# Softmax sums on GpSimd: two accumulators side by side, additions of 1152 columns, all nine key tiles in each half

**Profile.** How to read it: one execution, slowest core, us unless ns; L and a number is a source line. 1 busy time by engine, 2 the same in 40 slices (tenths; PEclk the granted TensorE clock), 3 DMA queues, 4 the chain that set the end, 5 groups by cost and what they waited for, 6 DMA issues and landing times.

```text
span 872.9 us, 18002 instructions
## 1 busy us (share of the span) xinstructions
PE 854.0 (98%) x7348; PEld 718.6 (82%) x7348; DVE 519.1 (59%) x746; ACT 416.7 (48%) x872; POOL 373.8 (43%) x255
## 2 busy tenths in 40 slices
PE   5999999999999999999999999999999999999997
PEld 4677777777777777779999999999999999999733
DVE  5788888888788888847644444434333433443423
ACT  3677777777777676674423323223232322332303
POOL 3989999999999999992000000000000000000000
PEclk9999999999999999999999999999999999999999
DMA  7112222422243221035202002000000000576998
GB/s 255 57 57 83 83 83 85 119 84 83 85 138 100 70 66 43 2 123 175 92 2 73 1 1 97 1 1 1 1 1 1 1 2 1 217 243 221 305 374 305
DMA packets 55763, 81.36 MB, mean 93 GB/s; under 512 B 7296, under 2 KB 41344, under 8 KB 55680
## 3 DMA queue, kind: packets, MB, share of 16 engines
q1 hardware_dynamic: 55680, 80.20, 28.1%
HBM read 75.33 MB, written 4.87 MB: 92 GB/s over the span
## 4 chain that ended last, share of the span: by engine, by line
PE 93%; DVE 4%; issue 1%; DMA 1%; ACT 1%; SPq 0%; ACTq 0%; DVEq 0%
PE psum L737 16%; PE psum L806 8%; PE psum L807 8%; PE psum L788 8%; PE psum L789 8%; PE psum L808 8%; PE psum L790 8%; PE psum L676 4%; PE psum L716 4%; PE psum L719 3%; PE psum L721 3%; PE psum L723 3%; DVE mx L1289 2%; PE psum L959 2%; PE psum L936 2%; PE psum L630 1%
## 5 line engine op out<-in xcount | busy, mean ns | idle before, releaser
L1074 ACT ACTIVATE pt<-psum 128x576 f32<-128x576 f32 x288 | 166.6, 654 | 39.4 <-PE psum L724 33.6
L1289 DVE TENSOR_REDUCE mx<-psum 128x2 f32<-128x1024 f32 x128 | 153.2, 1218 | 46.2 <-PE psum L677 45.9
L737 PE MATMUL psum<-pt,vs 128*64 128x288 f32 x1152 | 147.6, 409 | 0.9 <-ACT pt L1074 0.5
L1489 DVE TENSOR_SCALAR gf<-gf 128x384 f32<-128x384 f32 x96 | 35.0, 364 | 179.0 <-ACT gf L1207 179.0
L1207 ACT ACTIVATE gf<-psum 128x384 f32<-128x384 f32 x96 | 47.2, 492 | 193.2 <-PE psum L790 192.6
L806 PE MATMUL psum<-gh,W 128*128 128x384 f32 x384 | 131.6, 343 | 0.0
L737 PEld LDWEIGHTS psum<-pt,vs 128*64 128x64 f32 x1152 | 80.0, 137 | 62.0 <-issue 6.9
L807 PE MATMUL psum<-gl,W 128*128 128x384 f32 x384 | 128.4, 334 | 0.0
L808 PE MATMUL psum<-gh,W 128*128 128x384 f32 x384 | 128.4, 334 | 0.0
L788 PE MATMUL psum<-xh,W 128*128 128x384 f32 x384 | 128.4, 334 | 0.0
L790 PE MATMUL psum<-xh,W 128*128 128x384 f32 x384 | 128.3, 334 | 0.0
(11 more groups left out here) (171 smaller groups left out, 1981.1 us busy)
## 6 DMA issues: line engine op xcount, KB each, us to landing
ring<-in_w SPq DMA_DIRECT2D x62, 512.0 KB, 5.9
vs<-in_v SPq DMA_DIRECT2D x16, 576.0 KB, 5.0
kraw<-in_kT SPq DMA_DIRECT2D x15, 576.0 KB, 3.8
qraw<-in_qT SPq DMA_DIRECT2D x15, 576.0 KB, 4.0
out<-ob SPq DMA_DIRECT2D x18, 256.0 KB, 3.0
wst<-in_w_in SPq DMA_DIRECT2D x16, 256.0 KB, 2.8
wst<-in_w_out SPq DMA_DIRECT2D x16, 256.0 KB, 3.1
wst<-inverse_out SPq DMA_DIRECT2D x6, 288.0 KB, 4.5
```

What stands on the lines that cost most here:

```text
L737: ins = mm(psum[64 * s:64 * s + 64, o_bank(h), 0:HALF], vs[:, p % NB, s, kt * D:(kt + 1) * D], pt[:, slot_in_pt(i), s, :], start=(kt == 0) ...
L1074: act.activation(pt[:, slot_in_pt(i), :, :], t_pair(h, kt)[:, :, 0:HALF], ACT.Exp, scale=SCALE).then_inc(s_exp, 1)
L1289: dve.tensor_reduce(mx[:, b, u // 2, :, u % 2], unit_pair(unit), AX.X, ALU.max).then_inc(s_red, 1)
```

**Timings so far.**

- time, median of 3 runs: 875.38 us (873.9 to 876.23)
- profiled execution: its own time, its span: 874.74 us, 872.9 us
- TensorE busy (matmuls): 854.0 us, 98% of the span
- VectorE, ScalarE busy: 519.1 us, 416.7 us
- GpSimd busy: 373.8 us, 43%, all of it before 400 us
- granted TensorE clock, mean: 0.998
- chain that ended last: PE 93%, DVE 4%, issue 1%, DMA 1%, ACT 1%

**Computes.**

```python
def _attn_ref(q, k, v):                        # (4, 8, 1152, 64)
    q_pool = q.reshape(B, H, S // 2, 2, D).mean(axis=3)
    scores = scale * np.matmul(q_pool, k.transpose(0, 1, 3, 2))
    scores = scores - np.max(scores, axis=-1, keepdims=True)
    attn = np.exp(scores)
    attn = attn / (np.sum(attn, axis=-1, keepdims=True) + 1e-09)
    return np.matmul(attn, v)
# then h = x @ w_in; elu(h) @ w_out; then the soft mixture (logits, two softmaxes, experts with relu)
```

**Modification.** The two accumulators lie side by side, so one addition of 1152 columns takes two neighbouring slots of `pt`: tiles (0,1)+(2,3), then (4,5), (6,7), then tile 8 alone, and the two accumulators are added. Where a pair would run over the end of the 14 slots, it is done as two additions. All nine tiles are now added in each half, the last included. The remainder of the keys is one subtraction of 1152 columns. The accumulators are in other buffers, with the waits that go with it.

```diff
--- before.py
+++ after.py
@@ -88,8 +88,8 @@
 
     x = sb("x", [P, NCH, PB, CH])
 
+    acc_early, = overlay(("acc_early", [P, 2, 2, 2, HALF], F32))
     xh = sb("xh", [P, PB, CH], F32R)
-    acc2_early, = overlay(("acc2_early", [P, 2, HALF], F32))
     xl = sb("xl", [P, PB, CH], F32R)
     W_EARLY = 5
     NBATCH = NP // PB
@@ -290,23 +290,39 @@
 
     ROW_BLOCKS = (slice(0, 5), slice(0, 5), slice(0, 4), slice(0, 4))
 
-    ADDED_AT = (1, 1, 2, 2, 3, 4, 5, 6, 7)
+    def slot_in_pt(i):
+
+        return (i + 1) % NPT
+
+    def additions(h):
+
+        steps = []
+        for tiles in ((0, 1, 2, 3), (4, 5), (6, 7)):
+            if any(slot_in_pt(KT * h + kt) == NPT - 1 for kt in tiles[::2]):
+                steps += [tiles[0::2], tiles[1::2]]
+            else:
+                steps.append(tiles)
+        return steps + [(KT - 1,), ()]
+
+    def added_before(h):
+        return sum(len(additions(n)) for n in range(h))
+
+    def added_at(h, kt):
+
+        return next(n for n, tiles in enumerate(additions(h)) if kt in tiles) + 1
+
+    def both_sums(h):
+
+        if h < NH - 3:
+            return acc_early[:, h % 2, :, :, :]
+        if h == NH - 3:
+            return acc[:, :, :, :]
+        if h == NH - 2:
+            return qraw[:, :, :].rearrange("p e (s n) -> p e s n", s=2)
+        return vs[:, (NP - 3) % NB, :, :].rearrange("p e (s n) -> p e s n", s=2)
 
     NORMALIZED_AT = {11: ((0, 0, 2),), 13: ((0, 2, 3),), 15: ((0, 3, 4),), 19: ((1, 0, 2),), 21: ((1, 2, 4),),
                      23: ((2, 0, 2),), 25: ((2, 2, 3),), 27: ((2, 3, 4), (3, 0, 1)), 29: ((3, 1, 4),)}
-
-    def slot_in_pt(i):
-
-        return (i + 1) % NPT
-
-    def additions(h):
-        return 4 if h == NH - 1 else 7 + h % 2
-
-    def added_before(h):
-        return 7 * h + h // 2
-
-    def second_acc(h):
-        return acc2_early[:, :, :] if h < NH - 2 else qraw[:, 0, :].rearrange("p (s n) -> p s n", s=2)
 
     def g(n):
         return gf[:, n % NG, :]
@@ -623,17 +639,10 @@
 
         def sums(h):
             o = psum[:, sum_bank(h), :]
-            by_pool = additions(h)
-            pe.wait_ge(s_acc, added_before(h) + by_pool)
+            pe.wait_ge(s_acc, added_before(h + 1))
             for n in range(4):
                 queries = slice(n % 2 * QUARTER, (n % 2 + 1) * QUARTER)
-                ins = mm(o[32 * n:32 * n + 32, 0:QUARTER], ones[:, 0:32], acc[:, h % 2, n // 2, queries], start=True,
-                         stop=(by_pool == KT - 1))
-            for kt in range(by_pool + 1, KT):
-                for n in range(4):
-                    queries = slice(n % 2 * QUARTER, (n % 2 + 1) * QUARTER)
-                    ins = mm(o[32 * n:32 * n + 32, 0:QUARTER], ones[:, 0:32], pt[:, slot_in_pt(KT * h + kt), n // 2, queries],
-                             start=False, stop=(kt == KT - 1))
+                ins = mm(o[32 * n:32 * n + 32, 0:QUARTER], ones[:, 0:32], both_sums(h)[:, 0, n // 2, queries], start=True, stop=True)
             if h < NH - 1:
                 ins.then_inc(s_SUM, 1)
             else:
@@ -706,7 +715,7 @@
                     pe.wait_ge(s_klo_first, 2 * p + 2)
                     pe.wait_ge(s_qlo_first, p + 1)
                 else:
-                    pe.wait_ge(s_klo, 2 * (p - 2) + 2)
+                    pe.wait_ge(s_klo, p - 1)
                     pe.wait_ge(s_qlo, p - 1)
             if (h, kt) == (1, 0):
                 pe.wait_ge(s_trc, 8)
@@ -1067,10 +1076,7 @@
             if i >= NPT:
                 h_old, kt_old = divmod(i - NPT, KT)
                 act.wait_ge(s_pv, i - NPT + 1)
-                if kt_old <= additions(h_old):
-                    act.wait_ge(s_acc, added_before(h_old) + ADDED_AT[kt_old])
-                else:
-                    act.wait_ge(s_SUM, h_old + 1)
+                act.wait_ge(s_acc, added_before(h_old) + added_at(h_old, kt_old))
             act.activation(pt[:, slot_in_pt(i), :, :], t_pair(h, kt)[:, :, 0:HALF], ACT.Exp, scale=SCALE).then_inc(s_exp, 1)
 
         def read_products(h):
@@ -1103,6 +1109,8 @@
             act.wait_ge(s_xn, c + 1)
             if c:
                 act.wait_ge(s_H, h_at[("H", c - 1, NF - 1)] + 1)
+            else:
+                act.wait_ge(s_SUM, NH - 3)
             act.copy(xh[:, :, :], x[:, c, :, :]).then_inc(s_xh, 1)
 
         act.wait_ge(s_qs_first, 1)
@@ -1350,14 +1358,13 @@
         def x_lo(c):
             dve.wait_ge(s_xh, c + 1)
             if c == 0:
-                dve.wait_ge(s_acc, added_before(NH - 2))
+                dve.wait_ge(s_SUM, NH - 3)
             dve.tensor_tensor(xl[:, :, :], x[:, c, :, :], xh[:, :, :].bitcast(F32), ALU.subtract).then_inc(s_xl, 1)
 
 
-        def keys_lo(p, part):
+        def keys_lo(p):
             dve.wait_ge(s_khr, 2 * p + 2)
-            some = slice(part * (SK // 2), (part + 1) * (SK // 2))
-            dve.tensor_tensor(klr[:, p % NB, some], kraw[:, p % NB, some], khr[:, p % NB, some].bitcast(F32), ALU.subtract)\
+            dve.tensor_tensor(klr[:, p % NB, :], kraw[:, p % NB, :], khr[:, p % NB, :].bitcast(F32), ALU.subtract)\
                .then_inc(s_klo, 1)
 
         def queries_lo(p):
@@ -1385,8 +1392,7 @@
                 for unit in units_within(h, kt):
                     reduce_unit(unit)
             if h % 2 == 0 and h and p + 1 < NP:
-                keys_lo(p + 1, 0)
-                keys_lo(p + 1, 1)
+                keys_lo(p + 1)
             if h % 2:
                 if h > 1 and p + 1 < NP:
                     queries_lo(p + 1)
@@ -1654,31 +1660,38 @@
             if h == 1:
                 first_keys_lo(1)
                 first_queries_lo(1)
-            a, b = acc[:, h % 2, :, :], second_acc(h)
-            done, nadd = added_before(h), additions(h)
+            sums, done = both_sums(h), added_before(h)
 
             def tile(kt):
                 return pt[:, slot_in_pt(KT * h + kt), :, :]
 
-            def add(to, one, other):
-                pool.tensor_tensor(to, one, other, ALU.add).then_inc(s_acc, 1)
-
-            pool.wait_ge(s_exp, KT * h + 2)
-            if h >= 2:
-                pool.wait_ge(s_SUM, h - 1)
-            add(a, tile(0), tile(1))
-            pool.wait_ge(s_exp, KT * h + 4)
-            if h:
-                pool.wait_ge(s_acc, done)
-            if h == NH - 2:
-                pool.wait_ge(s_qs, NP)
-            add(b, tile(2), tile(3))
-            for kt in range(4, nadd + 1):
-                pool.wait_ge(s_exp, KT * h + kt + 1)
-                pool.wait_ge(s_acc, done + kt - 3)
-                add((a, b)[kt % 2], (a, b)[kt % 2], tile(kt))
-            pool.wait_ge(s_acc, done + nadd - 1)
-            add(a, a, b)
+            def tiles(kt):
+                at = slot_in_pt(KT * h + kt)
+                return pt[:, at:at + 2, :, :]
+
+            for n, step in enumerate(additions(h)):
+                if step:
+                    pool.wait_ge(s_exp, KT * h + step[-1] + 1)
+                if n == 0 and h >= 2:
+                    pool.wait_ge(s_SUM, h - 1)
+                if n == 0 and h == NH - 2:
+                    pool.wait_ge(s_qs, NP)
+                if n == 0 and h == NH - 1:
+                    pool.wait_ge(s_pv, 2 * KT * (NP - 2))
+                if n:
+                    pool.wait_ge(s_acc, done + n)
+                if step == (0, 1, 2, 3):
+                    ins = pool.tensor_tensor(sums, tiles(0), tiles(2), ALU.add)
+                elif step in ((0, 2), (1, 3)):
+                    ins = pool.tensor_tensor(sums[:, step[0], :, :], tile(step[0]), tile(step[1]), ALU.add)
+                elif len(step) == 2:
+                    ins = pool.tensor_tensor(sums, sums, tiles(step[0]), ALU.add)
+                elif step:
+                    to = sums[:, step[0] % 2, :, :]
+                    ins = pool.tensor_tensor(to, to, tile(step[0]), ALU.add)
+                else:
+                    ins = pool.tensor_tensor(sums[:, 0, :, :], sums[:, 0, :, :], sums[:, 1, :, :], ALU.add)
+                ins.then_inc(s_acc, 1)
 
     ctx.close()
```

More of the change, by code:

```diff
@@ L291, in soft_moe_kernel @@
     ROW_BLOCKS = (slice(0, 5), slice(0, 5), slice(0, 4), slice(0, 4))
-    ADDED_AT = (1, 1, 2, 2, 3, 4, 5, 6, 7)
-    NORMALIZED_AT = {11: ((0, 0, 2),), 13: ((0, 2, 3),), 15: ((0, 3, 4),), 19: ((1, 0, 2),), 21: ((1, 2, 4),),
-                     23: ((2, 0, 2),), 25: ((2, 2, 3),), 27: ((2, 3, 4), (3, 0, 1)), 29: ((3, 1, 4),)}
     def slot_in_pt(i):
@@ L302, in additions @@
     def additions(h):
-        return 4 if h == NH - 1 else 7 + h % 2
-    def added_before(h):
-        return 7 * h + h // 2
-    def second_acc(h):
-        return acc2_early[:, :, :] if h < NH - 2 else qraw[:, 0, :].rearrange("p (s n) -> p s n", s=2)
+        steps = []
[5 more added lines that the diff above has]
+        return steps + [(KT - 1,), ()]
+    def added_before(h):
+        return sum(len(additions(n)) for n in range(h))
[9 more added lines that the diff above has]
```

(3 more changed lines are left out.)

**Effect.** New time over old: 1.0313, so slower.

The changed kernel takes 901.7 us (median of 4 runs, 901.04 to 902.72), the one before 875.12 us beside it: a ratio of 1.0313, 95% interval 1.0297 to 1.0329, or 26.6 us slower. The profiled execution has a span of 899.2 us, where it was 872.9.

The account below looks back on a forecast made before the run. GpSimd, nearly full like TensorE in the attention, was to set the pace: +25 us tile-widths, -7.5 instructions, +12 serial waits, about 30, taken as +22 after absorbed waiting; less 1 to 2 behind it, about +21: 896 us, range 884 to 904.

Parts of the forecast that it names:

- twenty more tile-widths: GpSimd's additions in the attention: 256 tile-widths in place of 236, at 1.27 us each, +25 us.
- the last half's sums: Matmuls in TensorE's program order among the first hidden blocks; GpSimd's last addition would end near 421 us, not 398.92.
- The cost of an addition: On GpSimd: fixed part 0.11 us per instruction, columns 1.27 us per tile-width; instructions fall from 236 to 168, -7.5 us.
- The forecast's way to a faster kernel: GpSimd's wide addition takes 2.2 us, a half about 10 us, TensorE stays the bound: 867 us; chance of faster 0.06.
- The serial term: GpSimd additions after a half's first wait for the one before, 136 where it was 32, each 0.12 us later: +12 us.
- the forecast's 22: GpSimd's stream grows by about 30 us, partly absorbed by its waiting for exponentials: taken as +22 us.
- The waits for exponentials: GpSimd's 7.6 us of waiting for exponentials would absorb most of their own size of its stream's growth.
- the tile slots: The 14 slots of `pt`: they and the sums' waits would hold TensorE until GpSimd's last addition, near 421 us.
- 1 to 2 us back: TensorE's work behind the last sums stays as before, less 1 to 2 us of the last half's removed matmuls.

**Why the prediction held, and which of its terms did not.**

The forecast was 896 us, 21 us slower, from this chain: GpSimd is as full as TensorE in the attention, twenty more tile-widths and serial waits lengthen its stream, and the last half's sums stand in TensorE's program order. The measured time is 901.7 us, 26.6 us slower, within the forecast's range of 884 to 904.

**The main cause is the tile count.** GpSimd was busy 98.56 of 100 us, and the change gave it 256 tile-widths of 576 columns in place of 236. With all nine tiles added in the old narrow form, and nothing else of the change, the kernel took 895.6 us against 875.03, 20.6 us more, and GpSimd was busy 99.37 of 100 us. With those tiles given back in the changed kernel it took 881.55 us, 20.2 us less. Doing and undoing agree, and the two parts add up: 20.6 us for the tiles alone and 6.5 us for the change without them make 27.1, against 26.6 for both. With four tile-widths of the last half alone given back it took 893.76 us, so the loss is not made at the end only.

**The cost of an addition was priced rightly.** The forecast had 1.27 us per tile-width and a fixed 0.11 us, which is 2.65 us for a wide addition; undisturbed ones take 2.62 to 2.67 us. The forecast's way to a faster kernel, a wide addition of 2.2 us, would have needed the width to save nearly 0.6 us; against two narrow ones 1.38 us apart it saves 0.1. By the Trainium skill (GPSIMD Engine Reference, "Elementwise — side-by-side cycle accounting") a `tensor_tensor` addition on GpSimd costs about 2.6 cycles per element and 4497 ns for 2048 fp32 elements; an estimate from that is 2.2 ns per column. This case's trace agrees, with (2.64 - 1.42) us over 576 columns, 2.1 ns.

**The serial term was too small.** The forecast took each of the 104 newly dependent additions as 0.12 us later, 12 us in all. Behind a narrow addition the gap is 0.08 us, but behind a wide one 0.14 to 0.15 us, which is 0.18 us later than the old overlap of 0.04. A wide addition and its gap take 2.79 us, where two narrow ones took 2.76, so the width saves nothing once the next addition has to wait. With 88 of the gaps behind a wide addition the term comes to about 18 us, an estimate. Idle time before GpSimd's four main dependent groups is 16.3 us in the trace (8.1 + 5.3 + 2.3 + 0.6 for the split pairs) where the old final additions had 2.3.

From its first addition to the end of the last, GpSimd took 399.9 us in the changed kernel (24.94 to 424.80) and 395.8 us with nine narrow tiles (23.47 to 419.25): 4.1 us for the form. The first addition also started 1.5 us later, after a wait for the input's transfer that was longer in that execution (6.65 against 5.01 us) and a wait for more tiles; in other profiled executions with wide additions it started between 22.36 and 26.20 us. With the 4.1 us it makes up the 5.6 us between the ends of the two streams. The medians differ by 6.1 us, the two profiled executions by 4.3.

Against the kernel before (22.85 to 398.92, 376.1 us) the stream grew by 23.8 us, close to the forecast's 22, and this is in part luck: the serial term was 6 us too small, but another moved the other way. The additions took 29 us more than undisturbed ones of 1.42 and 2.64 us would, where in the kernel before and with nine narrow tiles it was 34 (estimates from the groups' mean times). So it is not collisions with VectorE that lengthened the stream. The waits for exponentials absorbed less than forecast: they fell from 9.1 us to 4.2, where the forecast counted on most of 7.6.

**A cost was missed: wide additions can hold VectorE longer.** The forecast had TensorE held by the tile slots and by the waits for the sums. The sums held it for 7.2 us, the last ones; most of its waiting was for row maxima from VectorE, 16.8 us, before 3.0. VectorE's and GpSimd's timelines of the changed kernel, for the same stretch:

```profile
160.91 2.87 DVE L1372 TENSOR_TENSOR qlr<-qs,qhr 128x576 fp32r<-128x576 f32 x1
163.71 1.38 DVE L1284 TENSOR_REDUCE qs<-qraw 128x576 f32<-128x1152 f32 x1
165.01 2.11 DVE L1349 TENSOR_TENSOR x<-x,wst 128x768 f32<-128x768 f32 x1
167.04 1.21 DVE L1297 TENSOR_REDUCE mx<-psum 128x2 f32<-128x1024 f32 x1
```

```profile
160.54 2.62 POOL L1684 TENSOR_TENSOR acc_early<-pt 128x1152 f32<-128x1152 f32 x1
163.31 6.30 POOL L1688 TENSOR_TENSOR acc_early<-acc_early,pt 128x1152 f32<-128x1152 f32 x2
```

The query remainder took 0.71 us at its shortest in the kernel before, where it began together with a narrow addition (0.04 us apart by the timelines); that addition took 2.03 us in place of 1.42:

```profile
368.27 0.71 DVE L1365 TENSOR_TENSOR qlr<-qs,qhr 128x576 fp32r<-128x576 f32 x1
```

```profile
368.23 2.03 POOL L1664 TENSOR_TENSOR acc_early<-acc_early,pt 128x576 f32<-128x576 f32 x1
```

In the changed kernel it starts during an addition and ends 0.6 us after that addition has ended, at 163.78 against 163.16: it seems to have waited for it. The normalization at 165.01 takes 2.11 us, and work of the same shape takes 0.95 us where GpSimd is silent; meanwhile the pair of additions takes 6.30 us in place of 5.4. The maxima stand behind such work in VectorE's order, and TensorE's score matmuls for the next maxima behind them, as TensorE's timeline of the changed kernel shows:

```profile
168.31 0.49 PE L685 MATMUL psum<-khr,qhr 64*128 64x512 f32 x1 [2.53 <-DVE mx L1297]
```

These 16.8 us are not a cost on top of the rest, as we read the runs. With nine narrow tiles the waits for maxima were 2.8 us, and TensorE waited 19.0 us for GpSimd's sums instead, 21.8 us in all; in the changed kernel the same two make 24.0 us (16.8 and 7.2). An engine held back by GpSimd waits somewhere, and what ends the wait is not always the cause. What the hold-ups cost by themselves shows when the tiles are given back: GpSimd is no longer the bound, TensorE still waits 6.4 us for maxima, and the kernel is 6.5 us slower than before. The width alone does not set the hold-up: in the kernel with the tiles given back, whose additions are as wide, the query remainder took 1116 ns on average, less than the 1188 of the kernel before, and 1954 in the changed kernel. So it matters where in GpSimd's stream VectorE's instructions fall:

```profile
L1389 DVE TENSOR_TENSOR qlr<-qs,qhr 128x576 fp32r<-128x576 f32 x14 | 15.6, 1116 | 0.0
```

How those 6.5 us divide between VectorE's hold-ups, the serial additions at the end, and the waits that came with the other buffers was not isolated.

**Behind the last sums the forecast expected 1 to 2 us back; 1.7 us were lost.** TensorE's last sums, in the kernel before and in the changed one:

```profile
400.34 0.45 PE L630 MATMUL psum<-acc,ones 128*32 128x144 f32 x8
400.61 1.16 PE L635 MATMUL psum<-pt,ones 128*32 128x144 f32 x32
```

```profile
424.94 0.71 PE L645 MATMUL psum<-vs,ones 128*32 128x144 f32 x8 [7.16 <-POOL vs L1693]
```

Before, GpSimd's last addition was ready 1.4 us ahead of TensorE (398.92 against 400.34); afterwards TensorE waited for it. The sums began 24.6 us later. From there to the end it is 472.6 us before and 474.3 after, although the 1.16 us of removed sums are gone. After its 7.2 us wait TensorE was granted 0.61 of full speed from 425 to 431 us, and 1.00 from 431 to 440, which costs about 2.3 us (an estimate, 0.39 of 6 us).

The wide key remainder is not what made the kernel slower: with two subtractions in its place the changed kernel took 903.87 us, and the intervals do not separate that from 901.7.

**What to carry to other kernels.**

When two engines are both full in a stage, taking work from one and giving it to the other pays only if the receiver has room in that stage; read its busy share there, not over the span (43% here, against 98.56% in the attention). Price a wider instruction by what it saves, its fixed part once (0.1 us of 2.76 here), and set against it the waits that it adds by being dependent and the time for which it keeps a shared resource. A falling busy share of the bottleneck, 98.56 to 95.23 us, need not be room. Look whether the gaps stand between its own dependent instructions.

**What the runs showed of the hardware that was not expected.**

- Two-input operations of VectorE and GpSimd on SBUF delay each other by about what is left of the other's instruction, as the timelines read: a query remainder that started 0.37 us into a wide addition took 2.87 us, and one that began together with a narrow addition took 0.71 us, the addition 2.03 in place of 1.42. So wide instructions lengthen the worst case. The query remainder of 576 columns took 1188 ns on average before and 1954 ns after, the 384-column normalization 1240 and 1931 ns; with GpSimd's additions wide but its tiles given back it was 1116 and 1924, so the mean hangs on where the instructions meet. The Trainium skill (GPSIMD Engine Reference, "Specifications") says that GpSimd's SBUF interfaces are shared with VectorE and that VectorE's instructions with two SBUF inputs contend for them. This case's trace agrees, by these numbers. Maxima read from PSUM were untouched, 1218 and 1217 ns.
- The gap between two dependent additions on GpSimd grew with the width of the first, from 0.08 us behind 576 columns to 0.14 to 0.15 us behind 1152.
- After a wait of 7.16 us TensorE ran at the lower of its two levels for some 4 to 5 us. In the kernel before with all nine tiles added by GpSimd, its 384-column matmuls lay 0.32 us apart from 408.04 us until about 411.6 (granted clock 0.50), and 0.17 us apart after that (1.00), the step between 1.2 and 2.4 GHz. Shorter waits did not always do it: in the changed kernel one of 2.53 us ended at 168.31 us and the clock stayed at 1.00 from 160 to 180, another of 2.53 us ended at 264.92 and it was 0.91 from 260 to 280.

```profile
406.92 0.71 PE L630 MATMUL psum<-acc,ones 128*32 128x144 f32 x8 [7.16 <-POOL acc L1664]
...
411.24 0.52 PE L790 MATMUL psum<-xh,W 128*128 128x384 f32 x1
411.56 0.46 PE L788 MATMUL psum<-xh,W 128*128 128x384 f32 x1
411.86 0.34 PE L789 MATMUL psum<-xl,W 128*128 128x384 f32 x1
412.04 0.34 PE L790 MATMUL psum<-xh,W 128*128 128x384 f32 x1
```
